# Gated linear attention with two expert layers: one 112-lane block for the carried state, and VectorE's preparation staggered over three parts

### What does this kernel compute?

```python
def _attn_ref(q, k, v, a_re, a_im):          # 4 batches, 8 heads, 768 steps, head dim 48, float32
    mag = np.sqrt(a_re * a_re + a_im * a_im)
    scale = np.minimum(mag, 0.999) / (mag + 1e-06)
    a_re_n, a_im_n = (a_re * scale, a_im * scale)
    for t in range(S):
        ar, ai = (a_re_n[:, :, t, :, None], a_im_n[:, :, t, :, None])
        new_re = ar * S_re - ai * S_im
        new_im = ar * S_im + ai * S_re
        kv = np.einsum('bhd,bhe->bhde', k[:, :, t], v[:, :, t])
        S_re, S_im = (new_re + kv, new_im)
        y[:, :, t] = np.einsum('bhd,bhde->bhe', q[:, :, t], S_re)
    return y
x = _moe_ref(x=attention, ...)               # (x @ w_a * (x @ w_b)) @ w_out: 3072 x 384, inner width 1536
return _moe2_ref(x=x, ...)                   # skip test, best of 8 experts (384 -> 1024 -> 384), gated, added to x
```

### Which lines change?

The state `zst` held head 0's and head 1's blocks in separate columns, each in its own 48 lanes, with the other half zero, so that the one tile of outputs that mixes both heads could use 112 lanes. Now both heads share the same 48 columns (two operations of 48 lanes become one of 112), and a small block `zmx` holds what the mixed tile reads. The three parts of `preparation` are interleaved: operations on other parts stand between an operation and the one that reads it. `newton` and `scale` for a single part keep their form.

```diff
@@ -123,7 +123,8 @@
         gg = sb("gg", [P, PAIRS, 3, CU])
         att = sb("att", [P, 2, PAIRS, CH])
         ktn = sb("ktn", [P, 2, PAIRS, LANES])
-        zst = sb("zst", [P, 2, PAIRS, 2 * D])
+        zst = sb("zst", [P, 2, PAIRS, D])
+        zmx = sb("zmx", [P, 2, PAIRS, P // 4])
@@ -420,13 +421,14 @@
                     pe.wait_ge(s["kt_copied"], 6 * u + 2 * j + 2)
                     pe.wait_ge(s["a_masked"], 6 * u + 2 * j + 2)
                     if par == 1 or j > 0:
-                        pe.wait_ge(s["z_ready"], 2 * (2 * CU - 1) * b + 2 * (CU * par + j))
+                        pe.wait_ge(s["z_ready"], 3 * (2 * CU - 1) * b + 3 * (CU * par + j))
                     for c in range(2):
                         for pr in range(PAIRS):
                             heads = vt[:, par, j, pr * LANES:(pr + 1) * LANES]
                             for v in range(2):
                                 own = slice(HOFF * v, HOFF * v + D)
-                                mm = pe.matmul(ps[own, UB + c, (2 * pr + v) * D:(2 * pr + v + 1) * D], ktn[:, c, pr, own], heads[:, own],
+                                keys_ = slice(0, HOFF) if v == 0 else own
+                                mm = pe.matmul(ps[keys_, UB + c, pr * D:(pr + 1) * D], ktn[:, c, pr, keys_], heads[:, own],
                                                start=True, stop=True, tile_position=(0, HOFF * v))
                     mm.then_inc(s["u_ready"], 1)
@@ -460,7 +462,8 @@
                                     n = ORDER[quad][x]
                                     pr, v = n // 3, None if mixed(n) else n % 3 // 2
                                     rows = slice(0, LANES) if v is None else slice(HOFF * v, HOFF * v + D)
-                                    mm = pe.matmul(block(n), zst[rows, c, pr, n % 3 * QUAD:(n % 3 + 1) * QUAD], lanes(t, pr, j, v), start=False,
+                                    z = zmx[rows, c, pr] if v is None else zst[rows, c, pr, v * (D - QUAD):v * (D - QUAD) + QUAD]
+                                    mm = pe.matmul(block(n), z, lanes(t, pr, j, v), start=False,
                                                    stop=(c == 1 and x == 2), skip_group_check=True,
                                                    tile_position=(rows.start, n % 4 * QUAD))
                     mm.then_inc(s["y_ready"], 1)
@@ -624,7 +627,7 @@
             def squares2(w, par, i):
                 x = PARTS[i]
-                act.wait_ge(s["prodd"], GRP * w + i + 1)
+                act.wait_ge(s["prodd"], 2 * (GRP * w + i + 1))
                 act.activation(gre[:, par, x], tp[:, 0, x], ACT.Square).then_inc(s["sq2"], 1)
@@ -838,6 +841,15 @@
                 mark(ins)
                 dve.wait_ge(s["dv"], base[0] + count[0])
+            def done(n):
+
+                dve.wait_ge(s["dv"], base[0] + n)
+
+            def marked(ins):
+
+                mark(ins)
+                return count[0]
+
             def preparation(w, par):
@@ -856,21 +868,44 @@
                         dve.scalar_tensor_tensor(t0[:, x], t0[:, x], 1e-18, t1[:, x], ALU.max, ALU.add)\
                            .then_inc(s["mag2"], 1)
+                def newtons(parts):
+
+                    first_, second_ = {}, {}
+                    for i in parts:
+                        x = PARTS[i]
+                        dve.wait_ge(s["y0"], GRP * w + i + 1)
+                        first_[i] = marked(dve.scalar_tensor_tensor(g1[:, x], g1[:, x], -0.5, t0[:, x], ALU.mult, ALU.mult))
+                    for i in parts:
+                        x = PARTS[i]
+                        done(first_[i])
+                        second_[i] = marked(dve.scalar_tensor_tensor(t1[:, x], g1[:, x], 1.5, t1[:, x], ALU.add, ALU.mult))
+                    for i in parts:
+                        x = PARTS[i]
+                        done(second_[i])
+                        dve.tensor_tensor(t0[:, x], t0[:, x], t1[:, x], ALU.mult).then_inc(s["mag"], 1)
+
                 def newton(i):
-
-                    x = PARTS[i]
-                    dve.wait_ge(s["y0"], GRP * w + i + 1)
-                    link(dve.scalar_tensor_tensor(g1[:, x], g1[:, x], -0.5, t0[:, x], ALU.mult, ALU.mult))
-                    link(dve.scalar_tensor_tensor(t1[:, x], g1[:, x], 1.5, t1[:, x], ALU.add, ALU.mult))
-                    dve.tensor_tensor(t0[:, x], t0[:, x], t1[:, x], ALU.mult).then_inc(s["mag"], 1)
+                    newtons((i,))
+
+                def scales(parts):
+
+                    first_, second_ = {}, {}
+                    for i in parts:
+                        x = PARTS[i]
+                        dve.wait_ge(s["r0"], GRP * w + i + 1)
+                        first_[i] = marked(dve.scalar_tensor_tensor(t1[:, x], t0[:, x], 1e-6, g1[:, x], ALU.add, ALU.mult))
+                    for i in parts:
+                        x = PARTS[i]
+                        done(first_[i])
+                        second_[i] = marked(dve.scalar_tensor_tensor(t1[:, x], t1[:, x], 2.0, g1[:, x], ALU.subtract, ALU.mult))
+                    for i in parts:
+                        x = PARTS[i]
+                        done(second_[i])
+                        mark(dve.scalar_tensor_tensor(t1[:, x], t0[:, x], 0.999, t1[:, x], ALU.min, ALU.mult))
+                    done(count[0])
                 def scale(i):
-
-                    x = PARTS[i]
-                    dve.wait_ge(s["r0"], GRP * w + i + 1)
-                    link(dve.scalar_tensor_tensor(t1[:, x], t0[:, x], 1e-6, g1[:, x], ALU.add, ALU.mult))
-                    link(dve.scalar_tensor_tensor(t1[:, x], t1[:, x], 2.0, g1[:, x], ALU.subtract, ALU.mult))
-                    link(dve.scalar_tensor_tensor(t1[:, x], t0[:, x], 0.999, t1[:, x], ALU.min, ALU.mult))
+                    scales((i,))
@@ -937,17 +972,39 @@
                     def scratch(g, at):
                         at *= PART
                         return g[:, at:at + size].rearrange("p (g k i) -> p g k i", k=k_, i=n)
-                    m = [[scratch(g2, 0), scratch(g2, 1)],
-                         [scratch(g1, part), scratch(g0, part)]]
+                    pair_ = ([scratch(g2, 0), scratch(g2, 1)], [scratch(tp[:, c, DC:], 0) for c in range(2)], [scratch(g2, 2), scratch(g2, 0)])[part]
+                    m = [pair_, [scratch(g1, part), scratch(g0, part)]]
                     rows_ = slice(part * gr, (part + 1) * gr)
                     now = [t5[:, c, rows_, 1:, 0:n] for c in range(2)]
                     was = [t5[:, c, rows_, :-1, n:n + 1].to_broadcast([P, gr, k_, n]) for c in range(2)]
-                    for x in range(2):
+                    return m, now, was
+
+                def spread_products(part):
+
+                    m, now, was = spread_of(part)
+                    for x in (1, 0):
                         for c in range(2):
-                            (link if x and c else mark)(dve.tensor_tensor(m[x][c], now[c], was[x], ALU.mult))
-                    mark(dve.tensor_tensor(now[0], m[0][0], m[1][1], ALU.subtract))
-                    link(dve.tensor_tensor(now[1], m[0][1], m[1][0], ALU.add))
-                    dve.nop().then_inc(s["prodd"], 1)
+                            if part == 2 and x == 0 and c == 1:
+                                dve.wait_ge(s["prodd"], 2 * (GRP * w + 1))
+                            mark(dve.tensor_tensor(m[x][c], now[c], was[x], ALU.mult))
+                    return count[0]
+
+                def spread_sums(part, products):
+
+                    m, now, _ = spread_of(part)
+                    done(products)
+                    dve.tensor_tensor(now[0], m[0][0], m[1][1], ALU.subtract).then_inc(s["prodd"], 1)
+                    dve.tensor_tensor(now[1], m[0][1], m[1][0], ALU.add).then_inc(s["prodd"], 1)
+
+                def spreads():
+
+                    first_ = spread_products(0)
+                    second_ = spread_products(1)
+                    spread_sums(0, first_)
+                    third_ = spread_products(2)
+                    spread_sums(1, second_)
+                    spread_sums(2, third_)
+                    dve.wait_ge(s["prodd"], 2 * (GRP * w + 2))
                 def carry():
@@ -983,18 +1040,31 @@
                         dve.wait_ge(s["sq2"], 2 * GRP * w + 2 * i + 2)
                         dve.tensor_tensor(g0[:, x], g0[:, x], g1[:, x], ALU.add).then_inc(s["norm2"], 1)
-                def factors(i):
+                def phases(i):
+
+                    dve.wait_ge(s["nr0"], GRP * w + i + 1)
+                    dve.tensor_tensor(g2[:, PARTS[i]], g0[:, PARTS[i]], g1[:, PARTS[i]], ALU.mult).then_inc(s["re_free"], 1)
+
+                def inverses(i):
                     x = PARTS[i]
-                    dve.wait_ge(s["nr0"], GRP * w + i + 1)
-                    dve.tensor_tensor(g2[:, x], g0[:, x], g1[:, x], ALU.mult).then_inc(s["re_free"], 1)
                     dve.wait_ge(s["re_free"], GRP * w + i + 1)
```

(69 more changed lines are left out.)

### What does the profiler show before the change?

One profiled execution on the slowest core, in us unless ns is written; L12 is line 12 of the kernel. 1 busy time (PEld: TensorE's weight loads), 2 busy tenths in 40 slices (PEclk: granted clock), 3 DMA queues, 4 the chain that ended last, 5 costly groups with the idle time before them and its releaser, 6 DMA issues. The chain is left out here.

```text
span 940.1 us, 18542 instructions
## 1 busy us (share of the span) xinstructions
PE 869.5 (92%) x7046; PEld 735.7 (78%) x7046; DVE 687.8 (73%) x1421; ACT 367.9 (39%) x817; POOL 147.3 (16%) x144
## 2 busy tenths in 40 slices
PE   0898889999999999989989999999999984999997
PEld 0597678788877777878878778877878864999997
DVE  5975998899799879969997998999233005876761
ACT  5654125324523532443245245324222124554541
POOL 1000012011111210211111012111101651011011
PEclk9958999999999999999999999999999995999999
DMA  9928262073127205420821262011127424576540
GB/s 226 208 83 220 49 105 68 19 143 83 46 58 146 60 27 115 103 48 27 177 52 35 59 144 69 19 60 47 39 86 241 145 88 146 203 240 234 186 157 27
DMA packets 82592, 100.78 MB, mean 107 GB/s; under 512 B 33638, under 2 KB 75256, under 8 KB 82496
## 3 DMA queue, kind: packets, MB, share of 16 engines
q1 hardware_dynamic: 66256, 76.29, 31.5%
q10 hardware_dynamic: 13680, 18.68, 7.1%
q0 software_dynamic: 2560, 4.51, 1.3%
HBM read 82.32 MB, written 15.77 MB: 104 GB/s over the span
## 5 line engine op out<-in xcount | busy, mean ns | idle before, releaser
L366 PE MATMUL ps<-s_wo,s_gsb 128*128 128x393 f32 x576 | 205.8, 495 | 0.0
L1238 POOL TENSOR_TENSOR s_gsb<-s_asb,s_bsb 128x384 f32<-128x384 f32 x96 | 104.6, 1090 | 573.5 <-ACT s_bsb L658 573.5
L366 PEld LDWEIGHTS ps<-s_wo,s_gsb 128*128 128x128 f32 x576 | 106.2, 190 | 58.3 <-POOL s_gsb L1238 3.2
L350 PE MATMUL ps<-s_xh,s_wah 128*128 128x384 f32 x288 | 86.5, 409 | 13.1 <-ACT s_asb L658 9.4
L658 ACT COPY s_asb<-ps 128x384 f32<-128x384 f32 x96 | 45.6, 475 | 107.2 <-PE ps L350 106.2
L350 PEld LDWEIGHTS ps<-s_xh,s_wah 128*128 128x128 f32 x288 | 51.0, 190 | 35.4 <-ACT s_asb L658 14.0
L658 ACT COPY s_bsb<-ps 128x384 f32<-128x384 f32 x96 | 45.6, 475 | 64.6 <-PE ps L350 64.5
L350 PE MATMUL ps<-s_xh,s_wbh 128*128 128x384 f32 x288 | 68.5, 347 | 0.0
L350 PE MATMUL ps<-s_xh,s_wal 128*128 128x384 f32 x288 | 66.7, 340 | 0.0
L350 PE MATMUL ps<-s_xl,s_wah 128*128 128x384 f32 x288 | 66.5, 340 | 0.0
L350 PE MATMUL ps<-s_xl,s_wbh 128*128 128x384 f32 x288 | 66.3, 339 | 0.0
(11 more groups left out here) (236 smaller groups left out, 1815.7 us busy)
## 6 DMA issues: line engine op xcount, KB each, us to landing
s_wo<-in_w_out ACTq DMA_DIRECT2D x95, 192.0 KB, 2.4
s_tp<-in_w SPq DMA_DIRECT2D x8, 1536.0 KB, 7.1
s_gim<-in_w SPq DMA_DIRECT2D x8, 1536.0 KB, 6.9
s_vt<-in_v_t SPq DMA_DIRECT2D x16, 288.0 KB, 7.1
out_rows<-s_x SPq DMA_DIRECT2D x21, 192.0 KB, 3.8
s_gim<-in_aim_t SPq DMA_DIRECT2D x16, 216.0 KB, 3.2
s_gre<-in_are_t SPq DMA_DIRECT2D x16, 216.0 KB, 4.4
s_qk<-in_k_t SPq DMA_DIRECT2D x16, 216.0 KB, 3.9
```

The lines of the kernel that those rows point to most:

```text
L350: mm = pe.matmul(ps[:, bank, 0:TG], w_[:, c, f * P:(f + 1) * P], x_[:, of, c], start=(i == 0), stop=(i == len(products) - 1))
L366: mm = pe.matmul(ps[:, DOWN + t, 0:ROW_OUT], gsb[:, n % 2, t * P:(t + 1) * P], wo[:, f % WO_BUFS], start=(f == 0), stop=(f == NF1 - 1))
L1238: pool.tensor_tensor(gsb[:, x % 2], asb[:, x % 2], bsb[:, x % 2], ALU.mult).then_inc(s["g_ready"], 1)
```

### What were the times without the change?

| | before |
|---|---|
| median of 3 runs | 940.11 us (939.25 to 947.06) |
| profiled execution | 941.88 us, span 940.1 us |
| mean granted TensorE clock | 0.965 |
| PE busy | 869.5 us (92%), 7046 matmuls |
| DVE busy | 687.8 us (73%), 1421 instructions |
| ACT busy | 367.9 us (39%) |
| POOL busy | 147.3 us (16%) |

### Did it help?

The edit cost 1.4% of the run time.

| | before | after |
|---|---|---|
| median | 939.68 us (934.31 to 947.06, 4 runs) | 949.98 us (943.08 to 958.28, 4 runs) |
| ratio | | 1.0145, 95% interval 1.0076 to 1.0213 |
| profiled execution | 941.88 us, span 940.1 us, clock 0.965 | 943.08 us, span 941.2 us, clock 0.971 |

What follows compares the result with a forecast made beforehand. TensorE, 92% busy, was taken as the bound, VectorE counting only where TensorE waits for it. Terms -8.4, -1.7, perhaps -1.5 and +1.5 us sum to -10.1 us; a little meets the next wait: 930.5 us, range 924.5 to 938.

Steps and rivals of the forecast that it cites:

- staggering saves little each time: VectorE's preparation: a dependent operation starts 0.58 us after the one ahead, an independent one 0.47; the spreads lose seven gaps, about 0.8 us.
- The shrinking of the four waits: Every second slot, ScalarE copies s_asb late behind VectorE's norm; norm 2.1 us earlier, four TensorE waits shrink: -8.4 us.
- The first slot's two waits ahead of the scores: First slot: TensorE waits twice for s_xl ahead of the scores, 4.5 us together; the change gives -1.7 us.
- The store of the carried state: Store of s_zst on VectorE: two operations become one and two small ones, an estimated 0.1 us less.
- The delay of the prologue: Prologue: staggered Newton step starts ScalarE's first weight casts some 2.4 us later; loads hide about half: +1.5 us.
- The forecast's road to slower: First spread part ends about 1 us later; if seven slots stall ScalarE's copies and prologue delay passes whole: near 949 us.

### Why was the prediction wrong?

**The main cause of the outcome** is that VectorE's last preparation stage, once staggered, is part of a run of 25 operations without a pause, some 11 us, and that GpSimd's product of the dense layer, when it starts beside the tenth of them or later, does not get through before VectorE pauses. It took up to 7.96 us instead of about 1.0, TensorE waited 11.9 us for such products and after each of the three longest waits ran at the lower of its two clock levels for a few us (granted clock 0.50, 1.2 GHz, from 224 to 227 us in the first of them); each of three slots that held a full one got longer by 5.6 to 6.1 us (86.4 us from one slot's product to the same one of the next, 80.7 before, in the first of them), which, less what the change gained elsewhere, makes 13 us from the first to the last product. With that stage alone put back, and all the rest of the change in, the longest product was 1.29 us and the kernel took 925.97 us, where the kernel before took 934.88 us beside it. With the stage kept and three pauses added per slot, the longest product was 2.73 us and the time 928.08 us; with a single one, 5.14 us and 925.66 us (one run). The end of the product moved with the pause each time.

**The step that failed** was "staggering saves little each time": the 0.11 us between a dependent operation's start and an independent one's was taken as pure loss on VectorE, off the critical path except at a few places, and the staggered last stage had no term in the sum at all. These gaps are also what let GpSimd in: measured, closing them in the last stage cost 18.8 us from the first to the last product, the difference between the whole change and the same with that stage put back. The forecast looked for who waits for VectorE's results, and had no term for an engine that waits for VectorE to stop. The trace before had a sign of it: single VectorE operations of 0.56 us show 1.25 to 1.35 us in the timeline just where a GpSimd product runs (1.35 us for the one at 225.97 us, beside a product that started at 225.88 us), the same exclusion seen from the other side.

The Trainium skill (SBUF — State Buffer, sections Who interferes with whom and Summary: rules for kernel authors) says that a VectorE instruction with two inputs in SBUF contends with a GpSimd instruction that reads SBUF, and that the second one to issue "fully blocks" until the first finishes. The traces agree on the exclusion: where the product got in, the VectorE operation beside it took 1.16 us instead of 0.35. They differ on its length: the longest products waited not for the one operation in front of them, 0.55 us, but for a run of more than a dozen, until the first pause. Only products that started beside the first or the sixth operation of such a run waited for that one operation alone.

**The terms that were right.** The shrinking of the four waits in which ScalarE copies s_asb late because it sits behind VectorE's norm was forecast at 8.4 of 9.4 us; it was 7.5 us (1.9 us left). The first slot's two waits ahead of the scores, for an operand that VectorE writes (s_xl), went from 4.5 to 1.9 us, 2.6 us against 1.7 forecast; with the last stage put back they were 3.0 us. With the last stage put back to its old order, the rest of the change takes 5.9 us off the stretch of the products, and the kernel's time is 0.9875 of before (0.9771 to 0.9979): the forecast of 930.5 us fits this kernel, not the one that was measured.

**Smaller misses.** The store of the carried state was to get 0.1 us shorter; its two operations took 1.10 us, the three that replace them 691 + 2 x 283 ns = 1.26 us in the mean, and 1.12 us where no GpSimd product got in beside them. The delay of the prologue was seen where it was expected: TensorE's first wait, for the first weight cast, grew from 21.2 to 23.1 us, and was 23.6 to 24.1 us in three more kernels with the staggered Newton step; how much of that reaches the end was not measured by itself, as the clock in that stretch changes from run to run by more. The forecast's road to slower, a stall of ScalarE's copies behind the longer first spread part, gave a time near the measured one (949 us) by luck, for a reason that the trace does not show: the wait for s_asb shrank.

### What carries over to other kernels?

Ahead of taking pauses out of an engine, ask who works in them: a second engine that the first can keep out may need exactly those. When another engine's unchanged instruction gets longer, look at its longest time, not its mean or median, and at what the first engine does from its start to its end. A short wait placed in a long unbroken run cost about 0.1 us here and took back most of what the run without a pause had lost.

### What did the runs show that was not expected?

- GpSimd can be kept out over the rest of a long run of VectorE operations that follow one another without a pause, 7 us here, and gets through about 0.85 us behind the beginning of the first pause (0.85, 0.88 and 0.86 us in three kernels). This held for products that started beside the tenth operation of the run or later; those beside the first or the sixth got in behind that operation (1.02 to 1.16 us). What lies between, and the reason, no run shows. The pause need not be long: with the last stage in its old order a pause of 0.03 us, between an operation and the one that waits for it, was enough.
- Once GpSimd has started its product in a pause, VectorE's next operation takes 0.7 to 0.8 us longer (1.16 instead of 0.35, 1.34 instead of 0.55, 1.06 instead of 0.35, 1.24 instead of 0.55 us).
- After each of the three idle stretches of TensorE of about 3.5 us its granted clock fell to 0.50 (1.2 GHz), and was 0.66 in the mean over the 5 us from 223 to 228 us in the first, so such a stall cost more than its length.
